# A two-layer MLP behind clustered attention: block products and second product taken in turn, matmul by matmul, in the second layer

### What is the reference?

```python
def _attn_ref(q, k, v, centroids):      # (2, 8, 768, 64), 16 clusters
    ...
    mask = q_assign[:, :, :, None] == k_assign[:, :, None, :]
    scores = np.where(mask, scale * np.matmul(q, k.transpose(0, 1, 3, 2)), -1e9)
    ...                                  # softmax
    return np.matmul(attn, v)

def _moe_ref(x, w_in, w_out):            # (1536, 512) x (512, 2048) x (2048, 512)
    h = x @ w_in
    g = np.maximum(h, 0.0) + np.log1p(np.exp(-np.abs(h)))
    return g @ w_out

def _moe2_ref(x, w_in, w_out):
    h = x @ w_in
    g = h * np.clip(h + 3.0, 0.0, 6.0) / 6.0
    return g @ w_out

def reference(...):
    return _moe2_ref(_moe_ref(x, ...), ...)
```

### Which lines change?

In steps whose second product belongs to the second layer, the block products 1 to 6 (of 0 to 6) now have one matmul of the second product behind each of their matmuls, 36 in all; block product 0 stays alone. The completion signal of a block product is given by its own last matmul as before. `second_out`, which issued three matmuls, became `second_one`, which issues one; its waits are unchanged. After the last step the remaining second product runs alone, as before.

```diff
-            def product(k, i):
+            def product(k, i, mixed=False):
...
+                at = 2 * 3 * (i - 1)
                 for d in range(2):
                     pe.matmul(dst, a_h[:, a, d], b_h[:, b, d], start=opens and d == 0, stop=False, skip_group_check=True)
+                    if mixed:
+                        second_one(k - 1, at + 3 * d)
                     pe.matmul(dst, a_h[:, a, d], b_l[:, b, d], start=False, stop=False, skip_group_check=True)
+                    if mixed:
+                        second_one(k - 1, at + 3 * d + 1)
                     last = pe.matmul(dst, a_l[:, a, d], b_h[:, b, d], start=False, stop=d == 1, skip_group_check=True)
-                last.then_inc(products, 1)
+                    if d == 1:
+                        last.then_inc(products, 1)
+                    if mixed:
+                        second_one(k - 1, at + 3 * d + 2)
...
-            def second_out(k, u):
-
-                e, step, f, m = k // STEPS, k % STEPS, u // NT, u % NT
+            def second_one(k, t):
+
+                e, step, u, which = k // STEPS, k % STEPS, t // 3, t % 3
+                f, m = u // NT, u % NT
                 q = 2 * k + f
-                if m == 0:
-                    hidden_wait(k, f)
...
+                if which == 0:
+                    if m == 0:
+                        hidden_wait(k, f)
...
+                    pe.matmul(acc[m], h_h[:, rows], w_h[:, :], start=opens, stop=False, skip_group_check=True)
+                elif which == 1:
+                    pe.matmul(acc[m], h_h[:, rows], w_l[:, :], start=False, stop=False, skip_group_check=True)
+                else:
+                    last = pe.matmul(acc[m], h_l[:, rows], w_h[:, :], start=False, stop=closes, skip_group_check=True)
...
-                    product(k, i)
+                    product(k, i, mixed=k - 1 >= 2 * STEPS and i > 0)
...
-                    else:
-                        for _ in range((0, 0, 0, 6, 0, 0, 6)[i]):
-                            second_out(k - 1, u)
                             u += 1
...
-            for u in range(2 * NT):
-                second_out(LAST_STEP - 1, u)
+            for t in range(2 * NT * 3):
+                second_one(LAST_STEP - 1, t)
```

More of the change, by code:

```diff
@@ L1420, in second_out @@
                 w_h, w_l, h_h, h_l = w_out_hi[q % 3], w_out_lo[q % 3], hid_hi[:, q % 3], hid_lo[:, q % 3]
-                if opens and e == 2:
-                    if m < DT:
-                        pe.wait_ge(y_wide_ready, DT + m + 1)
-                    else:
[L1425 to L1434, removed]
+                if which == 0:
+                    if m == 0:
+                        hidden_wait(k, f)
+                    if opens and e == 2:
+                        if m < DT:
+                            pe.wait_ge(y_wide_ready, DT + m + 1)
+                        else:
+                            pe.wait_ge(y_rest_ready, 2 + m - DT + 1)
+                    if opens and e == 3:
+                        pe.wait_ge(y_ready, m + 1)
+                    pe.matmul(acc[m], h_h[:, rows], w_h[:, :], start=opens, stop=False, skip_group_check=True)
+                elif which == 1:
+                    pe.matmul(acc[m], h_h[:, rows], w_l[:, :], start=False, stop=False, skip_group_check=True)
+                else:
+                    last = pe.matmul(acc[m], h_l[:, rows], w_h[:, :], start=False, stop=closes, skip_group_check=True)
+                    if m == NT - 1:
+                        last.then_inc(second_done, 1)
+                    elif closes:
+                        last.then_inc(acc_out, 1)
             def step_of(k):
@@ L1447, in step_of @@
                             second_wide(k - 1, u)
-                            u += 1
-                    else:
-                        for _ in range((0, 0, 0, 6, 0, 0, 6)[i]):
-                            second_out(k - 1, u)
                             u += 1
```

### Where does the old version spend its time?

One profiled execution on the slowest core, in us unless ns is written; L12 is line 12 of the kernel. 1 busy time (PEld: TensorE's weight loads), 2 busy tenths in 40 slices (PEclk: granted clock), 3 DMA queues, 4 the chain that ended last, 5 costly groups with the idle time before them and its releaser, 6 DMA issues.

```text
span 747.3 us, 13216 instructions
## 1 busy us (share of the span) xinstructions
PE 738.7 (99%) x4382; PEld 679.3 (91%) x4382; DVE 534.0 (71%) x790; ACT 520.4 (70%) x1061; POOL 553.4 (74%) x492
## 2 busy tenths in 40 slices
PE   9999999999999999999999999999999999999998
PEld 7899999999989888999999999999898998989987
DVE  5888988988987677785567867656777764564543
ACT  4788888888887777877797787765555556454533
POOL 6446659779749899897768989767987777765740
PEclk9999999999999999999999999999999999999999
DMA  7478677778761311222111212121121214113102
GB/s 208 109 175 189 167 172 189 170 173 198 182 182 53 103 56 57 87 70 72 57 57 57 98 58 71 57 100 57 56 71 57 91 64 148 65 57 96 31 29 85
DMA packets 43475, 76.19 MB, mean 102 GB/s; under 512 B 8560, under 2 KB 14928, under 8 KB 43408
## 3 DMA queue, kind: packets, MB, share of 16 engines
q1 hardware_dynamic: 43264, 75.05, 36.0%
q10 hardware_dynamic: 144, 0.30, 0.1%
HBM read 47.64 MB, written 4.67 MB: 70 GB/s over the span
## 4 chain that ended last, share of the span: by engine, by line
PE 94%; DVE 2%; ACT 2%; issue 1%; POOL 1%; DVEq 0%; ACTq 0%; POOLq 0%
PE s_ps L1374 10%; PE s_ps L1376 10%; PE s_ps L1375 10%; PE o_ps L1343 9%; PE pt_ps L1323 8%; PE s_ps L1309 5%; PE s_ps L1311 4%; PE pt_ps L1429 3%; PE pt_ps L1430 3%; PE pt_ps L1428 3%; PE s_ps L1266 2%; PE s_ps L1430 2%; PE s_ps L1429 2%; PE s_ps L1428 2%; PE s_ps L1397 2%; PE pt_ps L1397 2%
## 5 line engine op out<-in xcount | busy, mean ns | idle before, releaser
L656 POOL TENSOR_TENSOR a_lo<-w_in_raw,a_hi 128x512 fp32r<-128x512 f32 x96 | 125.6, 1321 | 65.7 <-ACT a_hi L922 65.2
L1374 PE MATMUL s_ps<-b_hi,a_hi 128*128 128x384 f32 x448 | 150.5, 336 | 1.1 <-DVE u L1101 1.0
L1376 PE MATMUL s_ps<-b_hi,a_lo 128*128 128x384 f32 x448 | 150.1, 335 | 0.0
L1375 PE MATMUL s_ps<-b_lo,a_hi 128*128 128x384 f32 x448 | 149.9, 335 | 0.0
L1181 DVE TENSOR_TENSOR hid_lo<-hid,hid_hi 128x384 fp32r<-128x384 f32 x128 | 125.3, 998 | 1.5 <-ACT hid_hi L908 0.8
L662 POOL TENSOR_TENSOR w_out_lo<-w_out_raw,w_out_hi 128x512 fp32r<-128x512 f32 x64 | 92.1, 1439 | 31.8 <-ACT w_out_hi L931 31.7
L1085 DVE TENSOR_TENSOR p_lo<-pt_ps,p_hi 128x512 fp32r<-128x512 f32 x144 | 99.0, 688 | 20.7 <-ACT p_hi L813 15.9
L813 ACT ACTIVATE p_hi<-pt_ps 128x512 fp32r<-128x512 f32 x144 | 85.8, 596 | 29.8 <-PE pt_ps L1323 29.8
L1079 DVE TENSOR_REDUCE neg_max<-s_ps 128x1 f32<-128x768 f32 x96 | 91.1, 948 | 0.7
L1374 PEld LDWEIGHTS s_ps<-b_hi,a_hi 128*128 128x128 f32 x448 | 84.0, 188 | 5.6 <-issue 1.8
L804 ACT ACTIVATE probs<-s_ps,neg_max 128x768 f32<-128x768 f32 x96 | 86.3, 899 | 1.2 <-DVE neg_max L1079 1.2
(11 more groups left out here) (191 smaller groups left out, 1852.7 us busy)
## 6 DMA issues: line engine op xcount, KB each, us to landing
w_in_raw<-in_w_in SPq DMA_DIRECT2D x64, 256.0 KB, 3.2
w_out_raw<-in_w_out SPq DMA_DIRECT2D x64, 256.0 KB, 2.6
qk_raw<-in_qk SPq DMA_DIRECT2D x16, 384.0 KB, 3.5
v_raw<-in_v SPq DMA_DIRECT2D x16, 192.0 KB, 3.9
kb<-qk_lo SPq DMA_DIRECT2D x16, 192.0 KB, 2.9
inv_all<-inv_dram SPq DMA_DIRECT2D x16, 192.0 KB, 3.5
o_low<-o_sb SPq DMA_DIRECT2D x16, 192.0 KB, 3.3
out_y<-y_out SPq DMA_DIRECT2D x12, 256.0 KB, 2.5
```

The source lines that it names most:

```text
L656: pool.tensor_tensor(lo[:, 2 * part:2 * part + 2], raw[:, part % 2], hi[:, 2 * part:2 * part + 2].bitcast(f32), ALU.subtract).then_inc(a_r ...
L1374: pe.matmul(dst, a_h[:, a, d], b_h[:, b, d], start=opens and d == 0, stop=False, skip_group_check=True)
L1375: pe.matmul(dst, a_h[:, a, d], b_l[:, b, d], start=False, stop=False, skip_group_check=True)
L1376: last = pe.matmul(dst, a_l[:, a, d], b_h[:, b, d], start=False, stop=d == 1, skip_group_check=True)
```

### What were the times without the change?

| | |
|---|---|
| time, median of 3 runs | 747.93 us (747.44 to 747.95) |
| profiled execution, its own time | 749.07 us |
| its span in the profile | 747.3 us |
| TensorE (PE) busy | 738.7 us, 99% |
| VectorE (DVE), ScalarE (ACT), GpSimd (POOL) busy | 534.0, 520.4, 553.4 us |
| granted TensorE clock | 1.00 in all stretches from 385 us on |

### Faster or slower?

New time over old: 1.0253, so slower.

The changed kernel takes 766.85 us (median of 4 runs, 766.1 to 766.88) against 747.94 us before: a ratio of 1.0253, with a 95% interval of 1.0241 to 1.0265. It is 18.9 us slower. The profiled execution has a span of 765.1 us.

What follows compares the result with a forecast made beforehand. TensorE was taken to bound the second layer. 747.9 + 15.4 (waits in 14 steps) + 2.4 (wait at the end) - 1 (new order) = 764.7, stated as 764.5 us, range 754 to 772.

Steps and rivals of the forecast that it cites:

- That TensorE bounds the layer and both kinds of matmul already run at streaming rate: Second layer, from 380 us: TensorE waits once, 0.5 us; product and second-product matmuls take 0.45 and 0.44 ns per column.
- That the new order moves two deadlines: Mixed steps: the seventh product now ends with the step; the first low part is wanted 1.2 us later.
- The size of one wait: TensorE waiting for low parts in 14 of 15 steps: 2.4 - 1.2 = 1.2 us, taken as 1.1, together 15.4 us.
- quicker low parts: VectorE's pair of low parts, 1.94 us, may get quicker, so each wait was taken as 1.1 instead of 1.2 us.
- The time that TensorE has: From the seventh product's end to the first low part's use: six product matmuls and one more, 1.2 us.
- The wait at the end: Ahead of the last second product, with no product ahead of it: TensorE waits the whole 2.4 us.
- That alternating is free or gains up to 1 us: Second layer's matmuls, all 78 of a step kept and only reordered: the new order gives at most 1 us in all.
- the rival case: Low parts shrink to about half and land in time; alternating banks saves 3.5 us: about 744.5 us; faster 0.05.

### Why was the prediction right?

The main cause of the 18.9 us is a missed deadline of VectorE: TensorE, which had waited once for 0.5 us from 380 us on, now waits once a step for the low parts of two hidden tiles, and once more at the end of the kernel. In the profiled execution the 14 waits within steps are 11.3 us, their restarts (the second matmul behind a wait starts 0.11 us late) 1.5 us and the last wait 2.0 us, 14.8 of the 19.1 us by which the stretch from step 18 to the end grew. The forecast was 764.5 us, slower, with a range of 754 to 772 us; the kernel took 766.85 us.

**That TensorE bounds the layer and both kinds of matmul already run at streaming rate** held: neither kind got faster in the new order, with 0.175 us from a product matmul's start to the next start and 0.234 us from a second-product matmul's, against 0.175 and 0.229 us before (by these, both stand at 0.45 ns per column before, while the forecast has 0.45 and 0.44).

**That the new order moves two deadlines** held, and two runs show the two sides of it. The old kernel's blocks of matmuls, placed so that only the deadlines of the change are kept, took 769.9 us. The turn by turn order, begun one block product later so that the deadline is relaxed, took 754.0 us. A third run left TensorE's order alone and moved one low part on VectorE ahead of the last sum, out from between the seventh product and the deadline: the chain went from 2.33 to 1.86 us, the usual wait from 0.73 to 0.28 us and the time to 759.9 us.

**The size of one wait** was forecast at 1.1 us and is 0.7 to 0.8 us in 12 steps, 0.81 us in the mean of the 14. The chain was mis-sized: last sum and two low parts were taken at 2.4 us from the sum's start, from a step in which the two low parts took 1.94 us. In a usual step after the change they take 1.48 us and the chain 1.95 us (616.87 to 618.82 us in the changed kernel's timeline). GpSimd's `w_out_lo` lay over 1.06 us of the low parts in the step of before (608.90 to 610.20 us) and over 0.60 us after the change (616.64 to 617.94 us). The forecast had allowed 0.1 us for quicker low parts, and it was 0.45 us. The time that TensorE has, counted at 1.2 us, is 1.28 us from the sum's start (616.87 to 618.15). It came out nearly right because two omissions cancel: the second-product matmul behind the seventh product's last one (0.23 us), and the 0.38 us from the start of that last matmul to the start of the sum, of which only its own 0.17 us was in the count. In the two longer waits the low parts took 1.96 and 2.12 us.

**The wait at the end** was forecast at 2.4 us and is 1.9 us, 2.0 with its restart; behind it, in the profiled execution, eight matmuls ran at half pace and lost 1.5 us, which the forecast did not have. A run without a fallen clock took 766.87 us as well, so it is not shown that these 1.5 us belong to the time.

**That alternating is free or gains up to 1 us** is the step that failed. It costs: a product matmul and a second-product matmul in turn take 0.4095 us instead of 0.4036, 3.0 us in all, and in the run that began one product later 0.4127 us a pair and 4.1 us. Its sign was wrong, and so was the hope of the rival case, that alternating banks saves 3 ns a matmul. With the restarts (1.5 us) and the half pace (1.5 us) it made up for the waits that came out smaller than forecast. In the profiled execution the terms are off by -4.1 us within steps (11.3 against 15.4), -0.4 at the end (2.0 against 2.4), +4.0 for the pairs (3.0 against -1.0), +1.5 for the restarts, +1.5 for the half pace, -0.8 for a wait of before that is gone and +0.6 for a rest without a name. That gives +2.3 us, and the time is 2.35 us above the forecast. So the mechanism was right, and that the number came so near is luck in part: errors of 5.3 us one way stand against 7.6 us the other.

The Trainium skill, page "SBUF — State Buffer", section "Who interferes with whom", says that a VectorE instruction with two SBUF inputs contends with a GpSimd instruction that reads SBUF, and that the later of the two is held up. The traces agree: the low part, with two inputs in SBUF, takes 0.55 us alone and 1.02 us with GpSimd's `w_out_lo` beside it, while the last sum, which reads one input from PSUM, takes 0.54 to 0.56 us in all the rows shown, also with `w_out_lo` beside it all the time (616.87 to 617.43 us in the changed kernel). The order shows too: in the run with one low part moved, the low part of 1.02 us started at 615.08, behind `w_out_lo` (614.39), and ended 0.42 us after it (615.68); the one of 0.55 us had started ahead of it.

### What carries over to other kernels?

When an engine at 99% gets its work in another order, at most the last per cent can be gained on it by closing gaps, so look at what it stops hiding: for every wait, write down when its producer may start (the last matmul of the product) and when its result is wanted, before and after, and run the producer's whole queue between the two, in program order. A mixed order pulls the first use forward and pushes the last result back at the same time; both ends eat the same slack. If such an order is wanted, start it one unit of work later, or move what doesn't depend on the last result ahead of it on the producing engine: here the first gave back 13 and the second 7 of the 19 us, and neither order beat the kernel before.

### What did the runs show of the hardware?

Matmuls of 384 and of 512 columns, each on its own weights and in different PSUM banks, take 6 to 9 ns per pair longer when they alternate than when each kind runs in a block (0.4095 and 0.4127 against 0.4036 us, means from 550 to 720 us). The cost has no name in the profile, since no wait is recorded for it, and it is not constant: three pairs take 1.22 us in some steps and 1.24 us in others of the same kernel, against 1.21 us in blocks, and a step nearly always keeps its pace to its end. In the changed kernel six of the 15 mixed steps and part of a seventh run at 1.22 us; with the order begun one block product later it is one step, and with the last mixed step put back into the old order one and part of another. What picks the pace is open.

After every wait of TensorE for the low parts, the distance from the first matmul (512 columns) to the next is 0.33 to 0.34 us instead of 0.23: about 0.11 us per wait on top of the wait.

In the profiled run of the changed kernel the granted clock fell to the lower level (1.2 of 2.4 GHz) about a microsecond after TensorE had gone on from its longest wait. The stretches show the mean of the two levels (columns: stretch, its length, TensorE busy, instructions, granted clock, DMA share, GB/s):

```profile
749.00:752.00 3.00, 1.24 (x7) 1.00 0.00 0
752.00:755.00 3.00, 3.00 (x9) 0.70 0.00 0
755.00:757.00 2.00, 2.00 (x7) 0.60 0.00 0
757.00:761.00 4.00, 4.00 (x19) 1.00 0.19 75
```

The matmuls behind that wait, in the timeline:

```profile
752.00 0.50 PE L1439 MATMUL s_ps<-w_out_hi,hid_hi 128*128 128x512 f32 x1 [1.76 <-DVE hid_lo L1181]
...
753.72 0.63 PE L1439 MATMUL pt_ps<-w_out_hi,hid_hi 128*128 128x512 f32 x1
754.15 0.63 PE L1441 MATMUL pt_ps<-w_out_lo,hid_hi 128*128 128x512 f32 x1
```

At 0.43 us from start to start instead of 0.23, eight of them cost 1.5 us. In its profiled execution the kernel that ran the second product in whole blocks ahead of the block products waited 2.2 us in the same place and kept its full clock, so the wait alone does not decide it. Other runs, of the kernel before too, show a mean granted clock of 0.998 as well (one of 749.04 us); where in them the clock fell is not known.
